# Chunks padded by the host and loaded on all partitions, an early table load, and a reordered weight split

**Profiler page.** The page is one execution under the profiler, slowest core; times in us unless marked ns, Lnnn a source line. Parts: engine busy times, 40 slices in busy tenths (PEclk is TensorE's granted clock), DMA queues, the critical chain, the costliest instruction groups (busy, mean ns, idle before and its releaser), DMA issues.

```text
span 2358.4 us, 40092 instructions
## 1 busy us (share of the span) xinstructions
PE 2311.1 (98%) x14262; PEld 2292.8 (97%) x14262; DVE 1067.6 (45%) x1878; ACT 722.3 (31%) x1261; POOL 528.3 (22%) x333
## 2 busy tenths in 40 slices
PE   7999999999999999999999999999999899999997
PEld 7999999999999999999999999999999899999997
DVE  9962444333233233333323323323346766666664
ACT  5651111111111111111111111111145556666664
POOL 5763202020120202202021020202024523233332
PEclk9999999999999999999999999999999999999999
DMA  6579000000000000000000000000004567777874
GB/s 157 123 182 57 3 24 27 0 27 0 27 27 0 27 0 27 3 24 27 0 27 0 27 27 0 27 0 0 10 33 162 167 204 243 239 239 251 258 249 115
DMA packets 78788, 179.00 MB, mean 76 GB/s; under 512 B 45376, under 2 KB 63552, under 8 KB 68496
## 3 DMA queue, kind: packets, MB, share of 16 engines
q1 hardware_dynamic: 65760, 156.29, 22.9%
q0 software_dynamic: 12976, 22.03, 4.4%
HBM read 155.88 MB, written 22.42 MB: 76 GB/s over the span
## 4 chain that ended last, share of the span: by engine, by line
PE 96%; DVE 2%; ACT 1%; issue 1%; DMA 0%; POOLq 0%; DVEq 0%; SPq 0%; ACTq 0%
PE bank L1464 42%; PE bank L1455 42%; PE bank L1376 2%; PE bank L1394 2%; PE bank L1627 2%; PE bank L1650 1%; PE bank L1391 1%; PE bank L1404 1%; PE bank L1578 1%; PE bank L1356 1%; PE bank L1526 1%; PE bank L1365 1%; PE bank L1520 0%; PE bank L1634 0%; DVE w_lo L1228 0%
## 5 line engine op out<-in xcount | busy, mean ns | idle before, releaser
L700 ACT ACTIVATE h_hi<-bank 128x384 fp32r<-128x384 f32 x512 | 252.1, 492 | 1331.1 <-PE bank L1455 1330.8
L1464 PE MATMUL bank<-w_hi,h_hi 128*128 128x384 f32 x1904 | 644.7, 339 | 12.6 <-DVE h_lo L1245 9.8
L1464 PE MATMUL bank<-w_lo,h_hi 128*128 128x384 f32 x1904 | 640.0, 336 | 0.0
L1464 PE MATMUL bank<-w_hi,h_lo 128*128 128x384 f32 x1904 | 639.3, 336 | 0.0
L1455 PE MATMUL bank<-x_hi,w_hi 128*128 (+1 forms) x1536 | 521.3, 339 | 0.0
L1455 PE MATMUL bank<-x_hi,w_lo 128*128 (+1 forms) x1536 | 519.6, 338 | 0.0
L1455 PE MATMUL bank<-x_lo,w_hi 128*128 (+1 forms) x1536 | 519.2, 338 | 0.0
L992 DVE SCALAR_TENSOR_TENSOR h_lo<-bank,h_hi 128x384 fp32r<-128x384 f32 x512 | 284.6, 558 | 394.4 <-ACT h_hi L700 380.2
L1003 DVE SCALAR_TENSOR_TENSOR acc<-bank,route,acc 128x384 f32 (+1 forms) x336 | 186.8, 611 | 571.1 <-PE bank L1464 570.9
L1464 PEld LDWEIGHTS bank<-w_hi,h_hi 128*128 128x128 f32 x1904 | 359.3, 189 | 13.7 <-issue 13.6
L533 POOL TENSOR_TENSOR w_hi<-raw,zero 128x1536 fp32r<-128x1536 f32 x32 | 88.0, 2751 | 1230.1 <-PE bank L1464 1198.6
(11 more groups left out here) (199 smaller groups left out, 2106.1 us busy)
## 6 DMA issues: line engine op xcount, KB each, us to landing
raw<-wts SPq DMA_DIRECT2D x80, 1536.0 KB, 6.9
qka_sb<-qka SPq DMA_DIRECT2D x48, 290.2 KB, 4.8
out_dram<-zrow SPq DMA_DIRECT2D x1, 5376.0 KB, 17.8
v_sb<-v SPq DMA_DIRECT2D x24, 192.0 KB, 2.6
x<-acc SPq DMA_DIRECT2D x8, 576.0 KB, 2.9
xg<-x,slot_in POOLq DMA_INDIRECT x55, 4.4
out_dram<-ys,slot_out POOLq DMA_INDIRECT x55, 6.8
x<-zrow SPq DMA_DIRECT2D x1, 768.0 KB, 19.8
```

The costliest lines, as they stand in the source:

```text
L700: act.activation(h_hi[:, f], ps_h[f][:, 0:TW], ACT.Relu).then_inc(s_hh, 1)
L1464: mm = pe.matmul(ps_o[s][:, 0:DM], hx, w, start=(first and n == 0), stop=(last and n == 2))
```

**Timings so far.**

- time, median of 3 runs: 2356.52 us (2356.2 to 2359.45)
- profiled execution: 2360.19 us
- its span in the trace: 2358.4 us
- PE busy: 2311.1 us (98%)
- DVE busy: 1067.6 us (45%)
- ACT busy: 722.3 us (31%)
- POOL busy: 528.3 us (22%)
- chain that ended last: PE 96%; DVE 2%; ACT 1%; issue 1%

**Reference program.**

```python
for t in range(S):
    state = alpha[:, :, t, :, None] * state + np.einsum('bhd,bhe->bhde', k[:, :, t], v[:, :, t])
    y[:, :, t] = np.einsum('bhd,bhde->bhe', q[:, :, t], state)
...
for e in range(E):                      # dense: every token, every expert
    h = np.maximum(x @ w1[e], 0.0)
    out += P[:, e:e + 1] * (h @ w2[e])
...
for e in range(E):                      # top-2: only the tokens that chose e
    h = np.maximum(x[mask] @ w1[e], 0.0)
    out[mask] += top2_w[mask, k, None] * (h @ w2[e])
```

**Patch.** The host lays each chunk out as 128 partitions of 3 x 4 x 129 elements: the first element of each group is 0 on the 48 used partitions of each half, and the unused partitions hold ones. One transfer loads a chunk, and VectorE's memsets of the chunk buffers are gone with the waits on them. ScalarE does a one-column activation right after the masks are built. GpSimd splits unit zero's second weights before the last low part instead of behind it, and TensorE's further dense steps of unit zero wait for all low parts.

```diff
@@ -334,15 +334,12 @@
         @block.sync
         def _(sp):
             def load_chunk(b, c):
-                for r, base in HALVES:
-                    sp.dma_start(qka_sb[base:base + D, c % NB].rearrange("d x g t -> d (x g t)"),
-                                 qka[b, c, r]).then_inc(s_in[c % NB], 16)
+                sp.dma_start(qka_sb[:, c % NB].rearrange("d x g t -> d (x g t)"), qka[b, c]).then_inc(s_in[c % NB], 16)
 
             def load_values(b, c):
                 sp.dma_start(v_sb[:, c % NB], v[b, c]).then_inc(s_vin[c % NB], 16)
 
             for c in range(NB):
-                sp.wait_ge(s_gap, c + 1)
                 load_chunk(0, c)
                 load_values(0, c)
             sp.dma_start(wr[:], w_route).then_inc(s_const, 16)
@@ -549,8 +546,8 @@
             with pool.Fori(1, B - 1) as b:
                 batch(b, False, False)
             batch(B - 1, False, True)
+            split_part(0, 0, 1, True)
             low_part(B - 1, C - 1)
-            split_part(0, 0, 1, True)
             split_unit(1, 1, True)
             with pool.Fori(1, E) as e:
                 for half in range(2):
@@ -684,6 +681,7 @@
 
             assert C % NB == 0 and C % 2 == 0
             act.wait_ge(s_masks, 1)
+            act.activation(col[:, 7, 0:1], one[:], ACT.Copy)
             single_queries(0, 0)
             copy_keys(0, 0)
             single_queries(0, 1)
@@ -895,13 +893,11 @@
             for primed in (s_st, s_ac, s_gl):
                 dve.sem_inc(primed, PRIMED)
             steps = Steps(dve, s_step)
-            for n in range(NB):
-                dve.memset(qka_sb[:, n], 1.0).then_inc(s_gap, 1)
             dve.memset(first_ones[:, :, 0:1], 1.0)
             dve.memset(first_ones[:, :, 1:GP], 0.0)
             dve.memset(last_inv[:, :, 0:P], 0.0)
             dve.memset(own[:], 0.0).then_inc(s_gap, 1)
-            dve.wait_ge(s_gap, NB + 1)
+            dve.wait_ge(s_gap, 1)
             for r, base in HALVES:
                 dve.memset(own[base:base + D, r * D:(r + 1) * D], 1.0)
 
@@ -909,7 +905,7 @@
 
 
                 n = c % NB
-                dve.wait_ge(s_in[n], 32 * (b * (C // NB) + c // NB + 1))
+                dve.wait_ge(s_in[n], 16 * (b * (C // NB) + c // NB + 1))
                 if not (isinstance(b, int) and b == 0) or c >= NB:
 
                     dve.wait_ge(s_st, b * (C - 1) + (c - NB + 1 if c >= NB else min(c + 1 - NB + 1, 0)) + PRIMED)
@@ -1479,6 +1475,8 @@
                 g = u * TS + j
                 first = isinstance(g, int) and g == 0
                 pe.wait_ge(s_spl, 2 * u + 1 + PRIMED)
+                if isinstance(u, int) and u == 0 and not first:
+                    pe.wait_ge(s_xs, B * C + PRIMED)
                 for f in range(FC):
                     up(f, *w1, lambda k: x_step(x_hi, j, k), lambda k: x_step(x_lo, j, k)).then_inc(s_hd, 1)
                     if first and f == 0:
@@ -1725,9 +1723,10 @@
 
 
     chunks = np.stack([inputs["alpha"], inputs["q"], inputs["k"]]).reshape(3, B, G, 2, C, P, D)
-    qka = np.zeros((B, C, 2, D, 3, G, GP), chunks.dtype)
-    qka[..., 1:GP] = chunks.transpose(1, 4, 3, 6, 0, 2, 5)
-    qka = qka.reshape(B, C, 2, D, 3 * G * GP)
+    qka = np.ones((B, C, 2, P // 2, 3, G, GP), chunks.dtype)
+    qka[:, :, :, 0:D, ..., 0] = 0.0
+    qka[:, :, :, 0:D, ..., 1:GP] = chunks.transpose(1, 4, 3, 6, 0, 2, 5)
+    qka = qka.reshape(B, C, P, 3 * G * GP)
     v = c(inputs["v"].reshape(B, H, C, P, D).transpose(0, 2, 3, 1, 4)).reshape(B, C, P, DM)
 
     def units(w1, w2):
```

**Predicted.** The prediction took TensorE's matmuls to bound the kernel, with two short stretches before and after the recurrence deciding: 2.1 + 2.8 = 4.9 us, so 2356.5 - 4.9 = 2351.6 us, range 2349.2 to 2354.2 us.

**Outcome.** The edit hardly moved the run time (-0.25%).

| | before | changed kernel |
|---|---|---|
| median, 12 runs each | 2356.99 us | 2353.54 us |
| lowest to highest | 2356.09 to 2361.03 us | 2348.79 to 2354.3 us |
| ratio, 95% interval | | 0.9975 [0.9967, 0.9982] |
| span of the profiled execution | 2358.4 us | 2351.9 us |
| PE / DVE / POOL busy | 2311.1 / 1067.6 / 528.3 us | 2310.7 / 1063.9 / 525.0 us |

The change makes the kernel faster by 0.18 to 0.33%. The ratio 0.9975 answers to 5.9 us, and so, nearly, do the means of the 12 runs (2357.74 and 2351.97 us); the two spans differ by 6.5 us, and the two medians by only 3.4 us. That these disagree is part of the story. Of the forecast's classes, the ratio points to "faster by over 0.2%", but its interval reaches across 0.2%, and the medians alone give 0.15%.

The account below looks back on a forecast made before the run.

Parts of the forecast that it names:

- the forecast's classes: Whole kernel: faster by over 0.2% with chance 0.53, within 0.2% 0.43, slower by over 0.2% 0.04.
- The seam: End of the recurrence: split moved behind the last output matmuls ends near 178.4, before up matmuls end at 182.5; 2.8 us won.
- The start: First chunk load: without memsets and with one issue it lands at about 6.6 us against 8.69; 2.1 us won.
- the issue can come at about 1.4, when VectorE now starts: Kernel start: with memsets dropped, SyncE issues the first chunk at about 1.4 us, not after the memset ending at 2.83.
- The reason given for a quick landing: First chunk: 792 KB goes onto all partitions, as a 1536 KB load landing in 6.9 us; estimated landing 4.8 to 5.5 us.
- The table load: Kernel start, ScalarE: the function table load overlaps other work and is given no gain.
- The prediction's rival: 160 to 180 us: low clock stretch lengthens by 10 us, costing 5 us; with no start gain, 2358.7 us; no separate chance.

**Why the prediction was right, and where it was off.**

**What made the kernel faster.** Two waits of TensorE, one at each end of the recurrence, got shorter by 3.1 and 2.9 us: at the start TensorE gets its first operands at 9.94 us and not at 13.05, and at the seam, the passage from the recurrence to the dense experts, it no longer sits idle for GpSimd's split of the second weights. With the weight split alone moved, the first down product came 3.10 us earlier; with the new loads alone, 2.96 us earlier; with both, 6.00 us (179.25 for 185.25 us). TensorE works almost without a wait in between, so both arrive undiminished, as the prediction argued.

**The seam: forecast 2.8 us, found 2.9.** The prediction argued that the split need only wait for the last output matmuls and that the low part of the last chunk, which stood ahead of it in GpSimd's queue, could go behind it. The idle time of 2.78 us ahead of the down product is gone, the split ends 3.8 us before it is needed, and the low part that had to step back costs nothing.

**The start: forecast 2.1 us, found 3.11. This is the term of the sum that was too small.** The step that failed was "the issue can come at about 1.4, when VectorE now starts": SyncE does not start with VectorE. It issued at 0.80 us, which is 0.6 of the missing 1.0 us. The rest is the landing, estimated at 4.8 to 5.5 us after the issue (its 6.6 us takes 5.2) and found at 4.80. The reason given for a quick landing, all partitions instead of 48, was not the one that held: with the same bytes on the same 128 partitions, but in two transfers, the first scan came at 6.63 instead of 5.60 us. One transfer instead of two is worth that 1 us. (In the four traces with one transfer the scan starts 4.64 to 4.88 us after the issue, in the three with two transfers 5.63 to 5.86 us after it.)

**What the memsets cost.** The prediction counted only the delay of the issue. With the memsets put back, the first scan started at 7.59 us, straight after VectorE's own work and with no wait for the load. Of the 3.1 us of the start, 1.1 come from the single transfer (the scan at 8.71 and at 7.59) and 2.0 from the memsets, which both delayed the issue and filled VectorE.

**The table load: forecast nothing, found nothing.** Without the early one, ScalarE's load of its function table, 1.28 us, stands at 7.59 us and its user still ends 0.6 us before TensorE asks for it; the kernel took 2351.13 us, ratio 0.9975 as with it, and at equal clock (below) 2353.57 and 2349.73 us, where the changed kernel took 2353.72 and 2349.61. The Trainium skill, page "ScalarE: Activation LUTs", section "What ACT_TABLE_LOAD costs", gives about 1283 ns for the load and about 1380 ns for a drain, for every switch to a different set. The load agrees with the trace; the drain doesn't show in it, as the copy starts 0.01 us after this first load.

**The rest, and the clock.** Behind the seam the changed kernel's profiled execution takes 2172.65 us and that of before 2173.15. Over all eight traces this remainder lies between 2172.2 and 2173.2 us, so half a microsecond of the 6.5 us between the spans is scatter. The prediction's rival was a longer low stretch of TensorE's clock at the seam: the granted clock has two levels, 1.2 and 2.4 GHz, and a low stretch is one at the lower level. The stretch did not get longer: it begins at 166.5 us in the profiled execution of before and at 163.5 us in that of the changed kernel, lasts 10.2 us in both, and the granted clock is 0.74 between 160 and 180 us in both. The rival's price, 5 us for 10 us at half speed, was of the right size: with the first load made to wait until 2.44 us, the seam had no low stretch, and TensorE's way from its wait for the logits to the down product took 11.15 us, not 15.95. So the stretch is not in every execution. The mean clock of a run sorts those of the changed kernel without overlap, and those of before roughly:

| mean clock of the run | before (33 runs) | changed kernel (12 runs) |
|---|---|---|
| 0.992 | 3 runs, median 2360.23 us | 7 runs, median 2353.72 us |
| 0.993 | 14 runs, 2357.96 us | none |
| 0.994 or 0.995 | 16 runs, 2356.52 us | 5 runs, 2349.61 us |

The runs of before are those timed beside the experiments; its low group is small, and its middle one reaches from 2356.57 to 2361.4 us, over both others. At equal clock the change is worth 6.5 us (low) and 6.9 us (high), in line with the two spans. The parts alone agree: the split is worth 3.3 and 4.0 us (2 runs in each group), the new loads 3.4 and 2.7 us (4 and 5 runs), and with the memsets put back the changed kernel loses 2.4 and 1.9 us (6 and 5 runs).

The medians differ by only 3.4 us because seven of twelve runs of the changed kernel drew the low clock and only a few of before. The forecast of 2351.6 us lies between the two groups of the changed kernel, where none of its runs lie: the sum was 1.1 us too small, and it started from a median of mostly high-clock runs but described a profiled execution with the low stretch. The range, 2349.2 to 2354.2 us, holds the medians of both groups, the lower one by only 0.4 us. That the median came within 2 us of the forecast is in part luck: a gain forecast too small and seven low draws pull opposite ways.

**What stays open.** Whether the new timing itself makes the low clock at the seam more frequent (7 of 12 here, 3 of 33 before) or whether that is chance. Without the early table load, which changes nothing in TensorE's work, it was 2 of 11, with the split alone 2 of 11, with the memsets back 6 of 11, with the new loads alone 4 of 11. (This counts a mean clock of 0.992 or less. Runs with 0.993 can have a low stretch elsewhere: that without the early table load had one of some 3 us near 21 us, and its six such runs lie 1.5 us above its three with 0.995, which is what 3 us at half speed cost. For the 14 of before, 1.4 us above the high group, no trace shows it.)

What decides between the patterns isn't settled. In the eight traces it goes with the very beginning: in the five with the low stretch at the seam, the first sixteen score matmuls took 3.07 to 3.15 us; in the three without it, 3.55 to 3.62, against 1.95 us for the next sixteen in all of them. That looks like the lower clock level lasting longer there, but it is argued from the durations alone: the granted clock in the traces' rows is 1.00 from the start. The seam's work, 0.36 us of waiting for the logits included, was the same, and that wait stands just ahead of the low stretch where there is one. The Trainium skill, page "TensorE: Matmul & The Clock Gate", section "What's actually happening", says that the number of slow first matmuls of one kernel differs from run to run. The 3.15 and 3.55 us of two kernels whose TensorE work starts at 9.94 and 9.89 us are in line with it; since each kernel has one trace, that it differs within one kernel isn't shown here.

**What to carry to other kernels.**

A buffer that needs a constant border can have it laid out by the host, and the gain is read from the trace: who held the first transfer back, and how busy the engine was that fills the border. Where the first work waits for a load, try one transfer: here it landed a microsecond sooner than two with the same bytes. When helper work stands in one engine's queue ahead of work that the main engine waits for, ask by when each result is needed and put the later one behind; here that is an exchange of two calls.

Before a few microseconds are judged by medians, look whether the runs fall into groups by their granted clock, and compare within a group.

**What was not expected of the hardware.**

TensorE's clock at a given point of the same work differs between executions by a whole stretch. With the first load issued 1.64 us later the kernel began later and yet passed the seam 2.83 us earlier, since its clock stayed at 1.00 where the profiled execution of the changed kernel had 0.74. At the seam that is 4.8 us (11.15 for 15.95 us from the wait for the logits to the down product), more than either part of the change. An execution can have a low stretch elsewhere instead; that without the early table load had a mean clock of 0.62 between 20 and 24 us, just behind TensorE's one wait for VectorE of 0.84 us, and 1.00 at the seam. The same wait of 0.84 us stands in the changed kernel's trace with a clock of 1.00 behind it.

A load of 792 KB in one transfer to 128 partitions landed in 4.80 us at the start of the kernel; the same bytes in two transfers took 5.82 us, and 594 KB in two transfers took 5.86 us (each until VectorE, which waited for it, started its scan).
